# Loading the pooled values one batch earlier in an attention, mixture-of-experts and feed-forward kernel

**Profile.** How to read it: one execution, slowest core, us unless ns; L and a number is a source line. 1 busy time by engine, 2 the same in 40 slices (tenths; PEclk the granted TensorE clock), 3 DMA queues, 4 the chain that set the end, 5 groups by cost and what they waited for, 6 DMA issues and landing times.

```text
span 2038.2 us, 36207 instructions
## 1 busy us (share of the span) xinstructions
PE 1906.4 (94%) x13072; PEld 1739.1 (85%) x13073; DVE 1004.5 (49%) x1982; ACT 820.7 (40%) x1720; POOL 532.4 (26%) x535
## 2 busy tenths in 40 slices
PE   5887935999999999999999979999999999999999
PEld 5887834989899999999998968999988999998898
DVE  3775753232321313131323227667777666777765
ACT  4775723232322313231323224444444444445444
POOL 2335342222122112211121222233222223223222
PEclk9987867999999999999999999999999999999999
DMA  8866415222231313131222221110000011000000
GB/s 209 188 140 133 102 27 179 72 97 82 78 103 53 123 41 128 52 129 41 95 80 80 102 89 49 45 48 31 31 31 31 31 44 49 31 31 31 31 31 21
DMA packets 88741, 152.35 MB, mean 75 GB/s; under 512 B 13216, under 2 KB 56352, under 8 KB 85888
## 3 DMA queue, kind: packets, MB, share of 16 engines
q1 hardware_dynamic: 62656, 98.98, 15.1%
q0 software_dynamic: 26048, 52.89, 9.7%
HBM read 111.51 MB, written 40.33 MB: 74 GB/s over the span
## 4 chain that ended last, share of the span: by engine, by line
PE 85%; DVE 6%; issue 4%; another core or an unknown queue 3%; DMA 1%; ACT 1%; DVEq 0%; POOL 0%; SPq 0%; ACTq 0%; POOLq 0%
PE banks L739 13%; PE banks L738 13%; PE banks L737 13%; PE banks L728 13%; PE banks L729 13%; PE banks L730 13%; PE banks L718 3%; PE banks L603 1%; PE banks L624 1%; PE banks L612 1%; DMA k_raw<-in_k 1%; DVE w_lo L1242 0%; DVE x_sb L1071 0%; PE banks L643 0%
## 5 line engine op out<-in xcount | busy, mean ns | idle before, releaser
L728 PE MATMUL banks<-x_hi,w_hi 128*128 128x256 f32 x2304 | 638.7, 277 | 4.7 <-DVE x_lo L1255 4.1
L729 PE MATMUL banks<-x_lo,w_hi 128*128 128x256 f32 x2304 | 638.0, 277 | 0.0
L730 PE MATMUL banks<-x_hi,w_lo 128*128 128x256 f32 x2304 | 638.0, 277 | 0.0
L737 PE MATMUL banks<-w_hi,h_hi 128*128 128x512 f32 x1184 | 467.2, 395 | 3.0 <-DVE h_lo L1279 3.0
L739 PE MATMUL banks<-w_hi,h_lo 128*128 128x512 f32 x1184 | 466.1, 394 | 0.0
L738 PE MATMUL banks<-w_lo,h_hi 128*128 128x512 f32 x1184 | 463.1, 391 | 0.0
L728 PEld LDWEIGHTS banks<-x_hi,w_hi 128*128 128x128 f32 x2304 | 434.2, 188 | 7.6 <-DVE x_lo L1255 4.9
L729 PEld LDWEIGHTS banks<-x_lo,w_hi 128*128 128x128 f32 x2304 | 434.3, 188 | 2.5
L730 PEld LDWEIGHTS banks<-x_hi,w_lo 128*128 128x128 f32 x2304 | 433.9, 188 | 0.0
L566 POOL TENSOR_SCALAR large<-u_sq 128x512 uint8<-128x512 f32 x144 | 222.4, 1545 | 584.7 <-ACT u_sq L990 317.1
L1262 DVE SCALAR_TENSOR_TENSOR h_lo<-banks,h_hi 128x512 fp32r<-128x512 f32 x144 | 99.6, 692 | 379.0 <-ACT h_hi L941 224.0
(11 more groups left out here) (142 smaller groups left out, 2115.2 us busy)
## 6 DMA issues: line engine op xcount, KB each, us to landing
w_raw<-in_moe_w SPq DMA_DIRECT2D x32, 1024.0 KB
y<-y_rows SPq DMA_DIRECT2D x18, 1024.0 KB, 5.1
q_sb<-in_q SPq DMA_DIRECT2D x32, 288.0 KB, 3.6
x_rows<-x_sb SPq DMA_DIRECT2D x32, 288.0 KB, 3.6
out_x<-y_sb SPq DMA_DIRECT2D x36, 256.0 KB, 2.1
k_raw<-in_k SPq DMA_DIRECT2D x16, 288.0 KB, 3.5
v_raw<-in_v SPq DMA_DIRECT2D x16, 288.0 KB
k_raw<-in_k POOLq DMA_DIRECT2D x16, 288.0 KB, 4.6
```

The costliest lines, as they stand in the source:

```text
L728: pe.matmul(part, hi, x_hi[:, c, :], start=(c == 0), stop=False)
L729: pe.matmul(part, hi, x_lo[:, c, :], start=False, stop=False)
L730: mm = pe.matmul(part, lo, x_hi[:, c, :], start=False, stop=(c == NC - 1))
L737: pe.matmul(p_y[m][:, :], hi, w_hi[par][:, o:o + DM], start=(j == 0), stop=False)
```

**Old kernel.**

- time, median of three runs: 2042.4 us (2040.04 to 2046.9)
- profiled execution, its own time: 2040.04 us
- its span: 2038.2 us
- TensorE busy in the span: 1906.4 us (94%)
- VectorE, ScalarE, GpSimd busy: 1004.5, 820.7, 532.4 us
- stretch 30 to 60 us: DMA 270 GB/s, TensorE busy 28.43 of 30 us
- stretch 120 to 150 us: DMA 134 GB/s, TensorE busy 23.95, VectorE 19.28 of 30 us
- stretch 150 to 180 us: DMA 132 GB/s, TensorE busy 23.67, VectorE 18.43 of 30 us

**Task.**

```python
def _attn_ref(q, k, v):                      # each (8, 8, 576, 64) float32: batch, head, row, dim
    k_p = k.reshape(B, H, Sp, pool, D).mean(axis=3)      # pool = 8, Sp = 72
    v_p = v.reshape(B, H, Sp, pool, D).mean(axis=3)
    scores = scale * np.matmul(q, k_p.transpose(0, 1, 3, 2))
    ...
    attn = np.exp(scores - max); attn /= sum
    return np.matmul(attn, v_p)

x = attn_out.transpose(0, 2, 1, 3).reshape(B * S, H * D)   # 4608 x 512
x = _moe_ref(x, ...)    # top 2 of 8 experts, relu(x @ w1[e]) @ w2[e]
out = _moe2_ref(x, ...) # h = x @ w_in; (h - tanh(h)) @ w_out
```

**Change tried.** The loads of v are issued in other places of SyncE's program. The load of part 1 of batch 1 goes into the part before the first body. In body b the load of part 0 of batch b+2 stands before the second load of q, no longer after the load of k; the load of part 1, which was that of batch b+1 early in the body, is now that of batch b+2, late in the body and in front of the load of k for batch b+2. The waits of each load, all transfers and the other engines' programs stay as they are.

```diff
             load_k(1, 0)
             load_v(1, 0)
+            load_v(1, 1)
             for c in range(2):
                 load_w(c, w_src(0, c))
...
                 if not is_first(b):
                     store_x(b - 1, 2)
+                if ahead:
+                    load_v(b + 2, 0)
                 if not is_last(b):
-                    load_v(b + 1, 1)
                     load_q(b + 1, 1)
                 if not (isinstance(b, int) and b < 2):
                     store_route(b - 2)
...
                 if not is_last(b):
                     load_q(b + 1, 2)
                 if ahead:
+                    load_v(b + 2, 1)
                     load_k(b + 2, 0)
-                    load_v(b + 2, 0)
                 store_x(b, 0)
                 if not is_last(b):
                     load_q(b + 1, 3)
```

**Estimate beforehand.** It took the attention stage as a loop of engine handoffs with no engine full; 24 us of lateness over six batches, about half hidden, leaves 13 us on 2042.4 us: 2055 us predicted, between 2044 and 2076.

**Effect.** New time over old: 1.0074, so slower.

The changed kernel takes 2057.1 us (median of five runs, 2055.09 to 2060.89) against 2042.4 us for the kernel before: 14.7 us slower, a ratio of 1.0074 with a 95% interval of 1.0057 to 1.0090. The profiled execution took 2058.17 us, its span is 2056.4 us.

A forecast was written before the change was run, and what follows sets the result against it.

The forecast's parts named there:

- a key load held behind a value load that must wait: SyncE's queue, attention stage: key load for batch b+2, issued at 122.26 us before, now waits until near 148.0 us.
- the change gains nothing: Value load, second half: goes once old values are pooled at 147.25 us, already at 147.32 us today, so no gain.
- The lateness: VectorE's wait for late keys in the attention stage: 4 us per batch, over six batches 24 us.
- The medians alone: Key load 3.5 us, accumulating load 4.6 us: keys at 156.1 us, wanted by VectorE at 154.98, so 1.1 us late.
- the burst and the value add: Value add lands later still; two x stores and two q loads released together; lateness estimated at 4 us per batch.
- Half hidden: About half the 24 us hides under VectorE's existing wait per batch, 6.54 us in the one shown, leaving 13 us.
- no engine is full in the attention stage: First 250 us or so: VectorE, ScalarE and TensorE hand heads on, none full; DMA carries 130 to 270 GB/s.
- The rival outcome, no loss at all: Attention stage: VectorE's existing wait hides all lateness, giving 2041 us; chance 0.16 for within 0.3%, 0.04 for faster.
- fewer DMAs around the first batches: Part of the 2041 us rival: fewer DMAs around the attention stage's first batches bring a microsecond or two.

**Why the prediction was right.**

**The cause was named rightly: a key load held behind a value load that must wait.** The main cause of the 14.7 us is that the keys of the next batch arrive too late for VectorE, since SyncE issues in program order and the value load put in front of the key load waits until the old values are pooled. With the key load put back in front of that value load, and everything else of the change kept, the kernel was 2.3 us slower than before (0.4 to 4.3) and not 15; with the key load alone made late, in the kernel before, it was 9.0 us slower (5.1 to 12.9).

**That the change gains nothing was right.** In the kernel before, the value load was already going out as soon as its buffer was pooled (147.32 us, behind 147.25), and it still does in the changed kernel (159.32 us, behind 159.00). The same holds for the other half of the values (157.26 us, behind 157.05, in the kernel before). Moving a load in the program does not move it in time when its wait is what holds it.

**The lateness was right as a sum.** The prediction estimated 4 us of waiting in each of six batches, 24 us in all. The changed kernel's timeline has 5.21, 4.08, 4.64, 3.46, 3.49 and 1.49 us before the keys of batches 2 to 7, 22.4 us in all, and the waits for values right behind them added another 0.7 to 2.2 us each. The medians alone gave only 1.1 us per batch: 8.1 us from the issue of the key load to the sum in the buffer (3.5 for the load, 4.6 for the add), which was too short; the other 2.9 us of the 4 were a guess at the burst and the value add, and they came out. In the body shown it took 10.7 us: issued at 160.09, the add issued at 164.92, the keys used at 170.78. Eight transfers of 288 KB leave in that burst; the prediction had named four of the six behind the value load and the key load, and a third store of x and a further key load came with them. DMA engines are shared by all who issue: the Trainium skill, in "DMA: Bandwidth & Descriptors", section "Issuing engines are not separate DMA queues", says that DMAs started by the scalar, sync or gpsimd engine run on the same 16 engines and interleave. By that, the burst on SyncE's queue could slow GpSimd's add. The trace agrees so far as the add took 5.9 us from issue to use in the burst, against a median of 4.6 us to landing before, but no run here shows that the transfers of the other queue are the reason.

**The other moved load was passed over.** The prediction says nothing of the first half of the values, which now stands in front of the second load of q. It waits for values that VectorE pools in the middle of the body and holds that load of q, the routing weights (`tok_w`) and a store of x with it. In the kernel before these went from 148.21 to 151.98 us; in the changed kernel:

```profile
174.49 0.63 SPq L312 DMA_DIRECT2D v_raw<-in_v  x1
176.11 0.02 SPq L301 DMA_DIRECT2D q_sb<-in_q  x1
176.22 0.89 SPq L350 DMA_DIRECT2D tok_w<-wt  x2
177.36 0.62 SPq L344 DMA_DIRECT2D x_rows<-x_sb  x1
```

This hold is also in the run with the keys put back in front, where the kernel lost 2.3 us (0.4 to 4.3) in all, so it is no main cause.

**Half hidden was right in size and only half right in the picture.** The prediction took half off the 24 us without working the half out, as if every batch had the idle time of the one that it had looked at, and the sum, 13 us, came near the 14.7 us measured. That the half came out is in part luck. The runs show an uneven loss: with the new order of loads kept in front of body 2 only, which makes the keys of batches 2 and 3 late, the kernel lost 8.2 us (5.1 to 11.1); with it kept from body 2 on only, which makes those of batches 4 to 7 late, it lost 4.1 us (2.0 to 6.3). The idle time with an unknown releaser, under which the prediction hid the half, is not there in the first batches: the first in VectorE's timeline of the kernel before is

```profile
92.36 0.60 DVE L1061 TENSOR_REDUCE mx<-banks 96x6 f32<-96x432 f32 x1 [2.78 <-remote]
```

and the keys of batches 2 and 3 are wanted at 62.50 and 87.49 us, ahead of it. The prediction also said that no engine is full in the attention stage. At 40 to 75 us of the kernel before TensorE is busy for 34.81 of 35 us, which leaves next to nothing to hide a wait in; at 145 to 180 us it is busy for 28.63. The windows view of the kernel before, with busy us of TensorE, its weight loads, VectorE, ScalarE and GpSimd, then granted clock, DMA share and GB/s:

```profile
40.00:75.00 35.00, 34.81 (x375) 33.98 (x374) 27.23 (x97) 31.41 (x109) 8.19 (x8) 1.00 1.02 226
...
145.00:180.00 35.00, 28.63 (x252) 27.50 (x253) 22.89 (x92) 21.64 (x76) 15.78 (x16) 0.80 0.62 135
```

And the same first stretch of the changed kernel, where TensorE loses 3.9 us of work (34.81 less 30.92):

```profile
40.00:75.00 35.00, 30.92 (x317) 29.96 (x316) 20.20 (x54) 25.10 (x84) 6.18 (x6) 1.00 0.76 178
```

In the later batches VectorE had one to three such idle times each, the longest 6.6 us. Together they shrink from 35.7 to 2.8 us at the row maximum, with 9.0 us at another line, when the key wait of 22.4 us comes in, and stand at 46.8 us when the keys alone are put back in front. The trace of the changed kernel falls 4.4 to 6.9 us behind at the first keys of a batch and makes most of it up by the second ones, except in the last batch.

**The rival outcome, no loss at all, did not come about.** It held that this idle time hides all of the lateness and that fewer DMAs around the first batches bring a microsecond or two. The idle time hides most of the lateness in batches 4 to 7 (with only these late VectorE stood idle for 16.1 us in front of their keys and values, and 4.1 us of it were lost). No gain from fewer DMAs shows in any run: with the keys put back in front, where such a gain would stand alone, the kernel was still 2.3 us slower than before.

**Still open.** Late keys alone cost 9 to 10 us, held stores and loads alone 2.3 us; the whole change costs 15. The intervals allow a plain sum or a further loss when both come together, and no run separates these. One candidate is TensorE's clock. In the changed kernel TensorE had almost nothing to do while late keys and values came in and were pooled, and then worked at a granted clock of 0.50, the lower of its two levels (1.2 and 2.4 GHz):

```profile
171.00:175.80 4.80, 0.23 (x3) 0.03 (x2) 3.26 (x9) 0.94 (x5) 3.94 (x5) 0.99 0.34 49
175.80:178.00 2.20, 2.18 (x14) 2.20 (x15) 1.84 (x8) 1.57 (x5) 1.90 (x3) 0.50 0.92 197
```

The kernel before has such stretches too (0.50 from 128.00 to 129.50 us), and up to the last matmul of the routing the mean granted clock is 0.87 in both traces. But the same 2002 matmuls show 220.65 us of busy time there before and 227.73 us after. How much of the loss is this is not shown.

Nor is it settled what the idle time with the unknown releaser is. The Trainium skill, in "Runtime: NRT & Kernel Launch", section "Instruction fetch mechanics", says that a taken branch whose target is not in the engine's window of instructions makes it fetch them by DMA before it goes on. By that rule the waits would be fetches in the loop bodies, which go on while the engine waits for keys, and so would hide under them. It fits that VectorE's idle times of this kind begin at 92.36 us, in the first body of its loop. But the traces do not bear it out: in the run with the keys put back in front, the two DMA queues of kind `instruction` show no packet between 128 and 250 us, where eight of the ten idle times end. So the cause of these idle times stays open.

**What to carry to other kernels.**

On a queue that issues in program order, the place of a transfer is set by the waits in front of it: moving a load earlier gains nothing if its own wait was what held it, and costs whatever stands behind it. Before such a move, read from the timeline when the wait ends and when each transfer behind it is needed, counting both loads where an accumulating one follows, and in a burst more than their medians: here 10.7 us from the first issue to use, where the medians give 8.1. Then price the lateness stretch by stretch, mostly in full where the engines are busy throughout and less where the batch already has idle time. Here VectorE's idle time in front of late keys and values was 11.4 us in two early batches, of which 8.2 us were lost, and 16.1 us in four later ones, of which 4.1 us were lost.

**What the runs showed that was not expected.**

An idle time with an unknown releaser, 35.7 us of VectorE's waits in the attention stage, nearly vanished when another wait came in front of it (2.8 us, with 9.0 us at another line) and returned when that wait was taken away (46.8 us). It looks like something that runs beside the engine's other waits and not like a cost that is added to them; what it is, no run shows.

The spread also differs. With the key load alone late, ten runs lay between 2049.42 and 2067.38 us, while ten runs of the changed kernel with keys in front lay between 2046.96 and 2049.90 us.
